# Attention in query blocks of 128, the last step of each pair holding 64 queries of both heads

**Profiler page.** How to read it: one execution, slowest core, us unless ns; L and a number is a source line. 1 busy time by engine, 2 the same in 40 slices (tenths; PEclk the granted TensorE clock), 3 DMA queues, 4 the chain that set the end, 5 groups by cost and what they waited for, 6 DMA issues and landing times.

```text
span 1113.3 us, 25026 instructions
## 1 busy us (share of the span) xinstructions
PE 1043.7 (94%) x9564; PEld 847.0 (76%) x9564; DVE 836.8 (75%) x1678; ACT 625.7 (56%) x996; POOL 216.1 (19%) x346
## 2 busy tenths in 40 slices
PE   4998799999989999999999999999995999999996
PEld 2443344444448989999999999999994988888985
DVE  2999889999995965666587655666667899999971
ACT  3987598999984523333363111111336687888881
POOL 2544345444541000000000000000002132222201
PEclk9999899999999999999999999999996999999999
DMA  3661021211105000000060000001264566777401
GB/s 78 170 174 49 27 59 51 65 49 49 42 17 199 30 2 2 1 2 1 2 222 7 26 26 27 26 27 56 85 252 140 191 263 262 276 268 270 164 14 50
DMA packets 56996, 103.53 MB, mean 93 GB/s; under 512 B 6224, under 2 KB 34640, under 8 KB 56912
## 3 DMA queue, kind: packets, MB, share of 16 engines
q1 hardware_dynamic: 54352, 91.33, 24.3%
q0 software_dynamic: 2560, 11.01, 3.2%
HBM read 91.32 MB, written 11.01 MB: 92 GB/s over the span
## 4 chain that ended last, share of the span: by engine, by line
PE 79%; DVE 8%; issue 5%; ACT 4%; POOL 1%; DMA 1%; DVEq 0%; ACTq 0%; SPq 0%; POOLq 0%
PE psum L1493 20%; PE psum L1426 20%; PE psum L1627 10%; PE psum L1613 9%; PE psum L1363 5%; PE psum L1375 5%; PE psum L1384 4%; DVE arena L928 2%; PE psum L1542 2%; ACT arena L636 2%; DVE arena L923 1%; PE psum L1395 1%; PE psum L1513 1%; POOL arena L511 1%; PE psum L1595 1%
## 5 line engine op out<-in xcount | busy, mean ns | idle before, releaser
L1493 PE MATMUL psum<-arena 128*128 128x224 f16 x2304 | 232.3, 259 | 0.0
L1426 PE MATMUL psum<-arena 128*128 128x224 f16 x2304 | 223.7, 259 | 0.0
L1426 PEld LDWEIGHTS psum<-arena 128*128 128x128 f16 x2304 | 220.0, 98 | 2.9 <-issue 1.5
L1493 PEld LDWEIGHTS psum<-arena 128*128 128x128 f16 x2304 | 215.8, 98 | 1.0 <-issue 0.2
L511 POOL TENSOR_SCALAR arena<-arena 112x448 f32<-112x448 f32 x192 | 121.8, 646 | 173.2 <-DVE arena L918 173.2
L636 ACT ACTIVATE arena<-arena 112x448 f32<-112x448 f32 x192 | 143.6, 751 | 4.3 <-DVE arena L930 4.1
L1384 PEld LDWEIGHTS psum<-arena 112*112 112x112 f32 x768 | 74.3, 135 | 87.1 <-POOL arena L511 54.1
L1627 PE MATMUL psum<-arena 128*112 128x384 f16 x768 | 127.1, 326 | 0.4 <-issue 0.4
L627 ACT ACTIVATE arena<-psum,arena 112x896 f32<-112x896 f32 x96 | 96.5, 1005 | 42.7 <-PE psum L1363 41.6
L1627 PEld LDWEIGHTS psum<-arena 128*112 128x112 f16 x768 | 99.3, 130 | 24.8 <-issue 0.8
L1613 PE MATMUL psum<-arena 128*128 128x224 f16 x1152 | 113.4, 261 | 3.5 <-DVE arena L1282 2.0
(11 more groups left out here) (221 smaller groups left out, 1294.4 us busy)
## 6 DMA issues: line engine op xcount, KB each, us to landing
arena<-moe_w SPq DMA_DIRECT2D x16, 3072.0 KB, 12.4
arena<-moe_w_out SPq DMA_DIRECT2D x32, 384.0 KB, 4.0
arena<-moe_w_in SPq DMA_DIRECT2D x16, 384.0 KB, 5.2
arena<-q SPq DMA_DIRECT2D x24, 224.0 KB, 2.9
arena<-k SPq DMA_DIRECT2D x24, 224.0 KB, 3.1
arena<-v SPq DMA_DIRECT2D x24, 224.0 KB, 2.6
y_rows<-arena SPq DMA_DIRECT2D x16, 336.0 KB, 3.2
arena<-y_rows,arena POOLq DMA_INDIRECT x16, 4.5
```

Of the source, the lines that this page charges most:

```text
L1426: last = pe.matmul(out, w_split[:, f, z, k * 128:(k + 1) * 128], x[u % 2][:, k, :], start=(k == 0 and m == 0), stop=(k == KD - 1 and m == 2))
L1493: last = pe.matmul(out, w_split[:, k, z, m * 128:(m + 1) * 128], g[u][:, k, :], start=(k == 0 and j == 0 and (0 < u < NU - 1 or m % 2 == 0 ...
```

**Old kernel.**

| what | value |
|---|---|
| median of 3 runs | 1114.72 us (1114.51 to 1116.65) |
| profiled execution, its own time | 1115.05 us |
| span of its profile | 1113.3 us |
| mean granted TensorE clock | 0.988 |
| busy: PE, PEld, DVE, ACT, POOL | 1043.7, 847.0, 836.8, 625.7, 216.1 us |
| chain that ended last | PE 79%, DVE 8%, issue 5%, ACT 4%, POOL 1% |

**Reference program.**

```python
# attention: q, k, v are (4, 12, 448, 64), cap is 30.0
scores = (1.0 / np.sqrt(64)) * np.matmul(q, k.transpose(0, 1, 3, 2))
scores = cap * np.tanh(scores / cap)
scores = scores - np.max(scores, axis=-1, keepdims=True)
attn = np.exp(scores)
attn = attn / (np.sum(attn, axis=-1, keepdims=True) + 1e-09)
x = np.matmul(attn, v)                    # -> (1792, 768)
# MLP: w_in is (768, 2048), w_out is (2048, 768)
h = np.maximum(x @ w_in, 0.0)
x = (h * h) @ w_out
# experts: greedy assignment by logits, 224 tokens for each of 8 experts
logits = x @ w_gate
out[mask_e] = np.maximum(x[mask_e] @ w1[e], 0.0) @ w2[e]
```

**Patch.** The chunks of a pair become three blocks of 128 queries (`WIDE`), each with both heads as two blocks of the tile, and a fourth with the remaining 64 queries (`REST`) of both heads one above the other on 128 partitions, as one block. Tanh, exponential, maximum, scaling and transpose then work on 128 partitions, and `blocks(i)` is 1 for the fourth step and 2 for the others. The copy of kT moves from the end of DVE's step c == 3 to the step c == 0 behind it. The maxima of w_in are taken in iterations 2 to 5, one piece in every second step, and its parts are made from iteration 6 on, three pieces in an iteration, in the steps 0, 4 and 5. The diff is whole but for its context lines at places that do not matter here.

```diff
@@ 
 ...
 G_WORDS = KF * UT
-FIRST, MEASURE, SPLIT = -1, 2, 4
+FIRST, MEASURE, SPLIT = -1, 2, 6
+WIDE = 128
+REST = S - 3 * WIDE
 BEHIND = 2
 ...
@@ 
 ...
         s_PT = sem("prob_T"); s_pT = sem("prob_T_kept"); s_PV = sem("pv"); s_X = sem("x_out")
-        s_ym = sem("y_max"); s_sp = sem("sync_waits_passed")
+        s_pe = sem("tensor_waits_passed"); s_ym = sem("y_max"); s_sp = sem("sync_waits_passed")
         s_rc, s_rt = sem("router_vector"), sem("router_tables")
 ...
@@ 
 ...
             return w_loaded[:, bass.ds(a + BEHIND, 1)].rearrange("p g n -> p (g n)")
+
+        def blocks(i):
+
+            return 1 if i % NC == NC - 1 else 2
+
+        def split_piece_of(it, i):
+
+            return 3 * it + ((0, 4, 5).index(i) - 3 * SPLIT)
+
+        def splits_at(it, i, part):
+
+            return part == "split" and i in (0, 4, 5) and (not isinstance(it, int) or split_piece_of(it, i) < NPIECE)
 
 ...
@@ 
 ...
                 if chunk_live(g + 1):
-                    slot = (i + 1) % 4
+                    slot, n = (i + 1) % 4, blocks(i + 1)
                     hold(s_r, g + 2)
-                    for h in range(2):
-                        pool.tensor_scalar(prob[slot][0:TP, h], prob[slot][0:TP, h], p_rs[slot][0:TP, h:h + 1], 1.0,
-                                           ALU.mult, ALU.mult).then_inc(s_Pn, 1)
+                    for h in range(n):
+                        pool.tensor_scalar(prob[slot][:, h], prob[slot][:, h], p_rs[slot][:, h:h + 1], 1.0,
+                                           ALU.mult, ALU.mult).then_inc(s_Pn, 2 // n)
                 if c < 2 and pair_live(P + 2):
 ...
@@ 
 ...
                 if chunk_live(g + 3):
-                    slot = (i + 3) % 4
+                    slot, n = (i + 3) % 4, blocks(i + 3)
                     wait(act, s_S, g + 4)
                     wait(act, s_PT, g)
-                    act.activation(prob[slot][0:TP], psum[0:TP, BANK_S:BANK_S + 2, 0:S], ACT.Tanh, scale=rcap_t[0:TP, :]).then_inc(s_T, 1)
+                    act.activation(prob[slot][:, 0:n], psum[:, BANK_S:BANK_S + n, 0:S], ACT.Tanh, scale=rcap_t).then_inc(s_T, 1)
+                if splits_at(it, i, part):
+                    win_hi(split_piece_of(it, i))
                 if c == 1 and pair_live(P - 2):
 ...
                 if chunk_live(g + 2):
-                    slot = (i + 2) % 4
+                    slot, n = (i + 2) % 4, blocks(i + 2)
                     wait(act, s_nb, g + 3)
-                    for h in range(2):
-                        act.activation(prob[slot][0:TP, h], prob[slot][0:TP, h], ACT.Exp, bias=p_nb[slot][0:TP, h:h + 1],
-                                       scale=cap_t[0:TP, :], accum_out=p_sum[slot][0:TP, h:h + 1]).then_inc(s_P, 1)
+                    for h in range(n):
+                        act.activation(prob[slot][:, h], prob[slot][:, h], ACT.Exp, bias=p_nb[slot][:, h:h + 1],
+                                       scale=cap_t, accum_out=p_sum[slot][:, h:h + 1]).then_inc(s_P, 2 // n)
                 if c == 2 and pair_live(P + 2):
 ...
                     act.activation(qT[(i // NC) % 2], psum[:, BANK_TR, 0:S], ACT.Copy).then_inc(s_qT, 1)
-                if part == "split" and c == 3:
-                    win_hi(2 * it + (i // NC - 2 * SPLIT))
                 if x0_step(it, i) == 3:
 ...
@@ 
 ...
                 if chunk_live(g + 1):
-                    slot = (i + 1) % 4
+                    slot, n = (i + 1) % 4, blocks(i + 1)
                     wait(dve, s_P, 2 * (g + 2))
-                    dve.tensor_scalar(p_sum[slot][0:TP], p_sum[slot][0:TP], EPS, None, ALU.add).then_inc(s_ad, 1)
+                    dve.tensor_scalar(p_sum[slot][:, 0:n], p_sum[slot][:, 0:n], EPS, None, ALU.add).then_inc(s_ad, 1)
                     wait(dve, s_ad, g + 2)
-                    dve.reciprocal(p_rs[slot][0:TP], p_sum[slot][0:TP]).then_inc(s_r, 1)
+                    dve.reciprocal(p_rs[slot][:, 0:n], p_sum[slot][:, 0:n]).then_inc(s_r, 1)
+                if c == 0 and pair_live(P + 1):
+                    wait(dve, s_tr, 2 * (P + 2))
+                    wait(dve, s_S, NC * P)
+                    dve.tensor_copy(kT[(i // NC + 1) % 2], psum[:, BANK_TR, 0:S]).then_inc(s_kT, 1)
                 if chunk_live(g - 1):
 ...
                     wait(dve, s_PV, NC * (2 * it + (i - 1) // NC - 1))
-                    dve.tensor_copy(pT[slot][0:TP, :, :, cc * TP:(cc + 1) * TP],
-                                    psum[0:TP, bank:bank + 2, 0:S].rearrange("p h (k q) -> p h k q", k=NC)).then_inc(s_pT, 1)
+                    if blocks(i - 1) == 2:
+                        dve.tensor_copy(pT[slot][0:TP, :, :, cc * WIDE:(cc + 1) * WIDE],
+                                        psum[0:TP, bank:bank + 2].rearrange("p h (k q) -> p h k q", k=NC)).then_inc(s_pT, 1)
+                    else:
+                        dve.tensor_copy(pT[slot][0:TP, :, :, cc * WIDE:S],
+                                        psum[0:TP, bank].rearrange("p (k h q) -> p h k q", k=NC, h=2)).then_inc(s_pT, 1)
                 if chunk_live(g + 3):
-                    slot = (i + 3) % 4
+                    slot, n = (i + 3) % 4, blocks(i + 3)
                     wait(dve, s_T, g + 4)
-                    dve.tensor_reduce(p_max[slot][0:TP], prob[slot][0:TP], AX.X, ALU.max).then_inc(s_mx, 1)
+                    dve.tensor_reduce(p_max[slot][:, 0:n], prob[slot][:, 0:n], AX.X, ALU.max).then_inc(s_mx, 1)
                     wait(dve, s_mx, g + 4)
-                    dve.tensor_scalar(p_nb[slot][0:TP], p_max[slot][0:TP], ncap_t[0:TP, :], None, ALU.mult).then_inc(s_nb, 1)
-                if c == 3 and pair_live(P + 2):
-                    wait(dve, s_tr, 2 * (P + 3))
-                    wait(dve, s_S, NC * (P + 1))
-                    dve.tensor_copy(kT[(i // NC) % 2], psum[:, BANK_TR, 0:S]).then_inc(s_kT, 1)
-                if part == "measure":
-                    dve.wait_ge(s_wi[i % 4], 16 * (2 * it + (i // 4 + 1 - 2 * MEASURE)))
-                    win_absmax(8 * it + (i - 8 * MEASURE))
-                if part == "split" and c == 3:
-                    win_lo(2 * it + (i // NC - 2 * SPLIT))
+                    dve.tensor_scalar(p_nb[slot][:, 0:n], p_max[slot][:, 0:n], ncap_t, None, ALU.mult).then_inc(s_nb, 1)
+                if part == "measure" and i % 2 == 0:
+                    dve.wait_ge(s_wi[i // 2], 16 * (it + (1 - MEASURE)))
+                    win_absmax(4 * it + (i // 2 - 4 * MEASURE))
+                if splits_at(it, i, part):
+                    win_lo(split_piece_of(it, i))
                 if x0_step(it, i) == 1:
 ...
@@ 
 ...
                     wait(pe, s_T, g + 3)
+                    if blocks(i + 3) == 1:
+                        pe.sem_inc(s_pe, 1)
                     for h in range(2):
                         rows = slice(D * h, D * h + D)
-                        last = pe.matmul(psum[0:TP, BANK_S + h, 0:S], qT[slot][rows, cc * TP:(cc + 1) * TP], kT[slot][rows],
-                                         start=True, stop=True)
+                        if blocks(i + 3) == 2:
+                            out, columns = psum[:, BANK_S + h, 0:S], slice(cc * WIDE, (cc + 1) * WIDE)
+                        else:
+                            out, columns = psum[REST * h:REST * h + REST, BANK_S, 0:S], slice(cc * WIDE, S)
+                        last = pe.matmul(out, qT[slot][rows, columns], kT[slot][rows], start=True, stop=True)
                     last.then_inc(s_S, 1)
 ...
@@ 
 ...
                     wait(pe, s_pT, g - 1)
-                    for h in range(2):
+                    for h in range(blocks(i)):
                         for kc in range(NC):
-                            last = pe.transpose(psum[0:TP, BANK_PT + 2 * (i % 2) + h, kc * TP:(kc + 1) * TP],
-                                                prob[i % 4][0:TP, h, kc * TP:(kc + 1) * TP], ident[0:TP, 0:TP])
+                            last = pe.transpose(psum[0:TP, BANK_PT + 2 * (i % 2) + h, kc * WIDE:(kc + 1) * WIDE],
+                                                prob[i % 4][:, h, kc * TP:(kc + 1) * TP], ident)
                     last.then_inc(s_PT, 1)
 ...
```

**Forecast.** Attention was taken as bound by PE, DVE and ACT at once, by DVE alone during w_in's maxima. From 262 to 254 us gives 8 us, plus some 2 us from the first four pairs: 1104 us forecast, range 1094 to 1112.

**After the run.** New time over old: 0.9923, so faster.

The changed kernel takes 1107.24 us (median of 4 runs, 1105.92 to 1108.04) against 1115.62 us for the kernel before in the same comparison (1114.51 to 1116.65). The ratio is 0.9923, with a 95% interval of 0.9912 to 0.9935: 8.4 us less. The profiled span is 1106.3 us for 1113.3 us.

A forecast was written before the change was run, and what follows sets the result against it.

The forecast's parts named there:

- the sum: Over the pairs carrying w_in's work: 4 x 15.1 + 16 x 12.6 = 262 us before, 8 x 13.1 + 12 x 12.4 = 254 us after.
- DVE alone is the limit: While w_in's maxima are taken: 18 steps in 68 us, 15.1 us a pair, DVE busy 90%, 0.95 us for each maximum.
- some 2 us from the first four pairs: A gain of some 2 us from the first four pairs, added to the 8 us from pairs carrying w_in's work.
- At the same busy share, 13.1 us a pair: Eight pairs carrying two maxima each: DVE works 12.1 us, which at an unchanged busy share makes 13.1 us a pair.
- DVE's 12.1 us of work: DVE in a pair with two maxima: 11.7 - 1.0 (no low part) - 0.5 + 1.9 = 12.1 us.
- the forecast's 68 us: Time of the 18 steps while w_in's maxima are taken before the change, with DVE busy 90%.
- bound by three engines at once: Attention from 152 us on: PE busy 94%, DVE 93% and ACT 91%, with a pair taking 12.6 us.
- About 12.4 us a pair: Twelve pairs carrying 1.33 low parts of w_in: DVE 11.5 us, PE 11.6 us, so about 12.4 us each.
- PE streams as many columns as before: PE in a pair: 28 transposes of 128 columns for 32 of 112, between nothing and 0.5 us less.
- 0.5 us a pair for the shorter maxima: DVE's row maxima in a pair go from four of 1.08 us to three and a half, 0.5 us less.
- over 1 us for ACT: ACT in a pair loses one exponential of eight and half a tanh, over 1 us.
- The strongest way to be slower: Fourth step's two score matmuls not overlapping: 1.0 us more PE in each of 24 pairs, about 1130 us; slower chance 0.07.

**Why the prediction was right.**

The forecast was 1104 us, 10 us less, with a range of 1094 to 1112 us; measured was 1107.24 us, 8.4 us less. The range and the direction hold, and the main reason too. The terms of the sum were off in both directions, and that they come out near 8.4 us is in part luck.

Lengths below are of stretches of eight steps (one iteration of the loop, two pairs), from the starts of TensorE's scores. The step c == 1 is the second of the four steps of a pair. A part of w_in is a high half made by ACT and a low half made by DVE. The halt is the one place where w_in's scale goes from DVE to TensorE and back, while TensorE stands still.

**The main cause.** The kernel is faster because the 16 maxima of w_in, 0.95 us each on DVE, were spread from two iterations over four. One in every step made a stretch of 29.2 us, and 33.7 us with the halt; one in every second step costs next to nothing, 25.07 us against 24.93 us in a stretch without any. The four stretches together fell from 113.5 to 104.3 us, 9.3 us. The forecast said that DVE alone is the limit while the maxima are taken, and this holds. TensorE has a wait of its own in these stretches, for ACT's copy of a pair's output; with that copy moved ahead of the tanh the kernel before still took 29.4 us for a stretch with a maximum in every step. In the changed kernel with the same move a stretch with maxima stayed at 25.07 us; with the maxima cut to one word besides, it fell to 23.53 us, PE was busy 48.0 of 48 us, and the kernel fell from 1097.4 to 1088.8 us. So in the changed kernel two limits lie close together, DVE's at 25.07 us and TensorE's wait at 24.93.

The other side of the move are the stretches with parts, three in an iteration where there were two: they take 2.5 us more (four of them, 103.5 for 101.0 us). The blocks of 128 keep that small: the spreading alone, on chunks of 112, gave 6.0 us in the stretches with maxima and lost 9.8 us in those with parts.

**The sum.** For the eight pairs that now carry maxima it had 4 x 15.1 + 4 x 12.6 = 110.8 us before and 8 x 13.1 = 104.8 us after. Measured were 113.5 and 104.3 us. The second fits only because two errors cancel: 13.1 us a pair was too high by 4.5 us in all, and the halt, which stood in the 15.1 us of before, was left out of the 13.1 us, though the change only moves it two iterations on; there it takes 4.0 us (29.03 for 25.07). For the pairs with parts the sum had 12 x 0.2 = 2.4 us less, and eight of them took 2.5 us more. The "some 2 us from the first four pairs", for which no row was named, were 0.65 us.

**"At the same busy share, 13.1 us a pair" for the spread maxima: too high.** Measured were 12.5 us a pair. DVE's 12.1 us of work was right (47.91 us busy in the 50.16 us of four pairs of the changed kernel: 12.0 us each), but the busy share of 93%, read in the part of attention without maxima, was no ceiling: DVE ran at 95.5% here. In the eight steps of the kernel before that carry a maximum each it ran at 97%, which the forecast's 68 us (84 to 152 us, DVE 90% busy) hid, as they had the halt in them. The changed kernel, then the kernel before:

```profile
113.09:163.25 50.16, 47.34 (x274) 22.64 (x272) 47.91 (x94) 38.83 (x81) 22.02 (x37) 1.00 0.19 55
```

```profile
87.88:117.11 29.23, 24.09 (x147) 11.43 (x145) 28.40 (x51) 22.79 (x46) 12.23 (x20) 1.00 0.16 48
```

(length, then busy us and count of PE, PEld, DVE.) The 93% came from a part that the forecast took to be bound by three engines at once; but the order of the work held TensorE up there once in every pair, and DVE's idle time in it was no need of its own. TensorE's product with v waits until ACT has copied the pair before out of the same bank, and ACT does that behind a tanh of 1.0 us. With nothing changed but the order of these two on ACT the changed kernel took 1097.4 us, and the kernel before 1111.3 us. In the kernel before this is the whole wait only where no part is made (the step falls from 3.6 to 2.75 us). Where parts are made, which is where the 93% was read, TensorE also waits 0.6 us in each pair for GpSimd, behind DVE's reciprocals and the low part of w_in, and eight steps fell only from 25.3 to 24.9 us.

**"About 12.4 us a pair" where the parts of w_in are made: too low.** Measured were 12.95 us. The sum of the engines' work had no place for order: the change put a high part of w_in (0.92 us on ACT) in front of that same copy once in an iteration, and the step c == 1 grew by as much, from 3.62 to 4.5 us. With the high part behind the copy the kernel took 1102.7 us and the pairs 12.55 us. Parts that cost ACT and DVE the same can cost 0.9 us of the kernel or nothing, by which instruction they stand before.

**"PE streams as many columns as before": right.** Once the wait is taken away, eight steps without w_in's work take 23.53 us in blocks of 128 and 23.54 us in chunks of 112. The fewer instructions gave TensorE nothing, though 28 transposes do what 32 did: in a pair they take three times 1.09 us and once 0.65, for four times 0.98, 3.92 us both.

**The blocks' own part.** The forecast gave 0.5 us a pair for the shorter maxima, and over 1 us for ACT. Neither shows where TensorE's wait is the limit. With the old placing of the maxima and parts, and kT's copy at its old place, the blocks alone took 1114.2 us against 1115.8, 1.6 us less. With the maxima and parts spread, blocks took 1107.2 us and chunks of 112 took 1120.0; with the high part behind the copy besides, 1102.7 and 1111.4. So the blocks are worth most where parts of w_in have to fit in. In the last of these kernels, with chunks of 112, the product with v waited 1.26 us for a DVE copy that stood behind a low part and a whole row maximum (1.08 us); the block of 64 queries has 0.61 us for that maximum and 0.68 for 1.09 us for the copy in the same step.

**What the forecast did not see at all** is that each half of the change, placed as it is there, loses alone. The spreading alone took 1120.0 us (4.3 us slower). The step ahead of c == 1 holds a part too, and with chunks of 112 it has a whole tanh (1.01 us) where the blocks have one of 0.64 us; ACT then began the tanh of the step c == 1 1.53 us behind that step's scores, for 1.07 us with the blocks, and TensorE waited 2.08 us for the copy behind it, for 1.56. The blocks alone took 1127.3 us (11.7 us slower): the change moves kT's copy behind the end of the step c == 3, where the low part of w_in then still stood, waiting for ACT, and the scores waited 1.2 us for the copy in every pair. With that copy back in place it was 1114.2 us. The whole change has no part in c == 3, and there the same move costs nothing: undone in the changed kernel it took 1108.2 us.

**The other side.** The strongest way to be slower, that the two score matmuls of the fourth step, which write one bank, do not overlap, did not come about. The timeline of the changed kernel, a fourth block and the one behind it:

```profile
241.26 0.97 PE L1387 MATMUL psum<-arena 64*64 64x448 f32 x4
...
244.09 1.02 PE L1387 MATMUL psum<-arena 64*128 64x448 f32 x4
```

Each score matmul is two instructions of the profile. The four of the fourth block, 0.56 us each, take 0.97 us together, and the first two of them 0.59 us; those of the blocks in two banks take 1.02 us. Both overlap. The Trainium skill ("PSUM — Partial Sum Buffer", section "PSUM bank collisions raise a hardware error") passes on that different column tiles may write one PSUM bank at the same time, on partitions of their own, and that different row tiles may not. The two matmuls here differ in both, and the measured overlap decides.

**How far the halt mattered.** Both kernels lose time where w_in's scale is exchanged; before, TensorE waits 3.70 us for DVE and the granted clock is 0.50 from 131 to 137 us. The halt makes its stretch 4.5 us longer before and 4.0 us longer in the changed kernel. Spreading the exchange over the next two steps, in the kernel with the copy first, took it from 1097.4 to 1092.75 us.

The Trainium skill ("Perfetto Trace Analysis", section "Identifying the Most-Contended Engine") says that the engine with the highest occupancy is the one to optimize first, and that TensorE's share of matmul time is no good measure of its headroom. For the maxima the trace agrees (DVE 97% busy with one in every step, TensorE 82%, and relieving DVE gave the 9.3 us). For the rest the shares alone do not lead to the remedy: DVE was 93% and TensorE 94% busy in the kernel before, and what took 9.8 us from the changed kernel was the order of two instructions on ACT, the engine with the lowest share of the three, found by what TensorE waited for.

**What to carry to other kernels.**

Where several engines are each over 90% busy, look in the timeline for the step of the period that is longer than its neighbours, and at what the engine that sets the pace waits for in it: the release of a single buffer belongs at the head of its engine's step, and extra work behind it. Extra work that is spread can cost next to nothing (0.14 us in eight steps here) while its engine's own sum stays under the period (12.0 of 12.5 us here) and it stands in front of nothing that another engine waits for; so compare sums with the period and not with a busy share, and leave some room, as DVE did not get over 97%. Test the halves of a change apart: here both, as placed, lose alone and win together, since each makes the room or the place that the other needs.

**What was not expected of the hardware.**

- In these operations more partitions cost nothing and more elements do: a row maximum over 896 elements took 1078 ns on 112 partitions and 1083 ns on 128, an exponential over 448 elements 751 and 750 ns; a row maximum over 448 elements took 609 ns, more than half the time.
- Eight transposes that stream 112 columns each take 0.98 us, eight of 128 columns 1.09 us and four of them 0.65 us. In a pair 32 of the first kind and 28 of the second stream the same 3584 columns and take the same 3.92 us, so the time goes with the streamed columns and not with the number of instructions.
- TensorE stood still for 3.70 us, to 132.39 us, and again for 0.79 us; from 131 to 137 us its granted clock was 0.50, which is 1.2 GHz of 2.4, and the scores took 1.84 us for 1.01. The Trainium skill ("TensorE: Matmul & The Clock Gate", section "What's actually happening") has the busy engine at 2.4 GHz and half of that as the throttled state; the trace agrees.
